# Interleaving the four quarters of TensorE in the small products of a chunked delta-rule attention

## The chip, the cores and the metric

One core of a Trainium2 chip runs the whole program. The metric is the device time of one execution in microseconds (us). The kernel before was timed in three executions; their median is the time before.

## What is computed

The reference runs three layers one after the other. The change touches only the first, a delta-rule attention over 4 batches, 8 heads, 768 tokens and 48 features:

```python
B, H, S, D = q.shape
k_n = k / (np.linalg.norm(k, axis=-1, keepdims=True) + 1e-06)
state = np.zeros((B, H, D, D), dtype=np.float32)
for t in range(S):
    kt, vt, bt = (k_n[:, :, t], v[:, :, t], beta[:, :, t, None])
    y[:, :, t] = np.einsum('bhd,bhde->bhe', q[:, :, t], state)
    v_old = np.einsum('bhde,bhd->bhe', state, kt)
    state = state + bt[:, :, :, None] * np.einsum('bhd,bhe->bhde', kt, vt - v_old)
```

Its output is the input of a Fourier mixing layer with a feed-forward part, and of a second mixing layer with sines and cosines. These two, the dense stage, follow the attention in the program and are the same in both kernels.

## The kernel before

**Chunks.** `attention` (line 84) cuts the 768 tokens into 12 chunks of 64 (`C = 64`, `NC = 12`) and solves each chunk with matrix products in place of the loop over tokens. There are 32 pairs of batch and head. They are held as `NG = 16` columns g on two halves of the 128 partitions: half h = 0 on partitions 0 to 63, h = 1 on 64 to 127. Group a = 0 is g 0 to 7 (batches 0 and 1), a = 1 is g 8 to 15.

**Quarters.** All these products are fp32 with at most 64 rows and 64 stationary columns, so that each uses one quarter of the 128x128 array: the row half is where its inputs lie, the column half is where its output lies. Keys and queries turned to features (`KQ`) lie on the row half r = g % 2, so a head with h and r uses the quarter of rows r and columns h. `STRAIGHT` lists the two quarters of the diagonal, (h, r) = (0, 0) and (1, 1); `CROSSED` the two off it (line 180). One fp32 product is two MATMUL records in the trace.

**The products of a chunk.** TensorE's program (lines 410 to 421) goes, for each c:
`predicted(c)`, keys times state (L346, 64 records); `corner(c, 0)` and `corner(c, 1)` (through the helper line L279, TT and Ab into a ring bank); `solve(c)` (L279, Yv and TT); half of `gram(c + 2)` (L318, 32 records); `hop(c, 1)` (L279, Yv and ET); the other half of `gram`; `hop(c, 2)`; `turn(c + 3)` (L299, transposes of K); `hop(c, 3)`; `outputs(c)`. The last one is the state product (L387, 64 records), queries times state (L396 for the crossed quarters, L403 for the straight ones, 64 records), and the product with PT (L279, 64 records). `pair` (line 277) issues its two halves on the two diagonal quarters; corner, solve, hop and the PT product all use it.

**The order inside a product.** In gram, predicted and the state product all straight tiles of the first bank come first, then the straight tiles of the second, then the crossed tiles of the first and of the second. Both quarters of one column half write the same partitions of a bank. A crossed group therefore waits, by a semaphore, for the straight group of its own bank (`s_gs`, `s_xs`, `s_ss`); the other bank's group lies in between. In queries times state the crossed tiles of both banks come first, then the straight tiles of bank 0, its PT product, the straight tiles of bank 1, its PT product (`s_oc`).

**Who waits for them.** ScalarE (lines 423 to 547, all its copies by the helper line L426) copies out of PSUM: gram into `Ab`, the turned keys into `KQ`, Y after each hop into `Yv` (each hop of group a waits for the copy of the hop before), the state into `Sv` (`grown`), the outputs into `Yo` (`output`), and builds the inverse `TT` (`spread` makes Ux, `placed` makes TT). Its order in a chunk is: Y copies and gram copies, `grown(c)`, `spread(c + 1)`, `output(c, 0)`, `placed(c + 1)`, `output(c, 1)`, `store(c)`. VectorE (lines 686 to 702) does `make_x` (L678, after `predicted`), `mask_e` for the two corners (L666), `blocks_in(c + 1)` (L598 to L617), `mask_p` for the first half of gram (L658), 14 elimination steps in two parts (L627 and L630) with `mask_p` for the second half between them, `scaled_u` (L639, Us), and `blocks_out` (L647, To), which ScalarE's `placed` turns into TT of the next chunk. Odd c have `norm` (L558) in VectorE's list, even c the 11 steps of `scale`.

**The ring.** Banks 0 to 2 are a ring: `take` (line 282) waits until the use three places earlier has been copied out. The uses of a chunk in order are two corners (E), four gram quarters (GP, u = 0 to 3), two transposes (T), two outputs (O). So GP with u = 3 waits for mask_p of u = 0, and the second transpose for mask_p of u = 2.

**Loads.** SyncE's queue loads v, q and k of later chunks (lines 239 to 244), behind `s_xe`, `s_O` and `s_S`. After the last chunk `last_store` writes the two output groups to X, group 0 on SyncE's queue and group 1 on ScalarE's; the dense stage begins when group 0 has landed.

Of the kernel before, what the change touches and what calls it, by code (L numbers as in the profile page):

```python
# [15 lines left out]
P = 128  # L16
# [67 lines left out]
def attention(nc, A, X, bank, block, sem, ident, preload):  # L84
    with ExitStack() as ph:
# [54 lines left out]
        s_xs, s_gs, s_ss, s_oc = sem("KS_straight"), sem("AP_straight"), sem("S_straight"), sem("QS_crossed")  # L140
        s_Y, s_ya, s_yd = sem("Y_product"), sem("Y_copied_first"), sem("Y_copied_second")
        s_warm = sem("root_table_loaded")
        s_S, s_se = sem("S_grown"), sem("S_copied")
        s_O, s_oe = sem("output_product"), sem("output_copied")
# [61 lines left out]
        def _(sp):  # L206
            def load_k(n):
                if there(n):
                    if n >= RK:
                        sp.wait_ge(s_S, 2 * (n - RK + 1))  # L210
                    sp.dma_start(Kb[:, n % RK, :, 0:D], A["k"][:, n]).then_inc(s_kd[n % RK], 16)
# [64 lines left out]
        def _(pe):  # L276
# [26 lines left out]
            def gram(n, parts):  # L303
# [4 lines left out]
                for tiles in (STRAIGHT, CROSSED):  # L308
                    for u in parts:
                        if tiles is STRAIGHT:  # L310
                            out = take("GP", n, u)
                        else:
                            out = ring("GP", n, u)
                            pe.wait_ge(s_gs, 4 * n + u + 1)
                        for m in (2 * u, 2 * u + 1):
                            for h, r in tiles:
                                j = 2 * m + r - 4 * u
                                mm = pe.matmul(out[half[h], j * P:(j + 1) * P], KQ[feat[r], n % RT, 0, m, h, :],  # L318
                                               KQ[feat[r], n % RT, :, m, h, :], start=True, stop=True, skip_group_check=True)
                        mm.then_inc(s_gs if tiles is STRAIGHT else s_gp, 1)  # L320
# [12 lines left out]
            def predicted(c):  # L333
# [4 lines left out]
                for tiles in (STRAIGHT, CROSSED):  # L338
                    for a in range(2):
                        if tiles is STRAIGHT:  # L340
                            pe.wait_ge(s_se, 2 * (c - 1) + a + 1)
                        else:
                            pe.wait_ge(s_xs, 2 * (c - 1) + a + 1)
                        for i, (h, g, m, r) in enumerate(heads(a, tiles)):
                            j = g - HG * a
                            mm = pe.matmul(chain(a)[half[h], j * D:(j + 1) * D], KQ[feat[r], c % RT, 0, m, h, :],  # L346
                                           Sv[feat[r], c % 2, 2 * m + h], start=tiles is STRAIGHT and i < 2, stop=True,
                                           skip_group_check=True)
                        mm.then_inc(s_xs if tiles is STRAIGHT else s_X, 1)
# [24 lines left out]
            def outputs(c):  # L374
# [4 lines left out]
                for tiles in (STRAIGHT, CROSSED):  # L379
                    for a in range(2):  # L380
                        if tiles is STRAIGHT:
                            pe.wait_ge((s_ya, s_yd)[a], 4 * c + 4)
                        else:
                            pe.wait_ge(s_ss, 2 * c + a + 1)
                        for i, (h, g, m, r) in enumerate(heads(a, tiles)):
                            j = 2 * (m - 4 * a) + h
                            mm = pe.matmul(state(a)[feat[r], j * D:(j + 1) * D], Kb[half[h], c % RK, g, 0:D],  # L387
                                           Yv[half[h], c % 2, g], start=c == 0 and tiles is STRAIGHT and i < 2, stop=True,
                                           skip_group_check=True)
# [1337 lines left out]
```

## Time and profile before

| | us |
|---|---|
| time before, median of 3 executions | 891.01 (888.12 to 897.99) |
| the profiled execution, its own time | 890.12 |
| span of its trace, first to last instruction | 888.0 |
| attention, 0 to 301.2 of the span | 301.2 |
| dense stage | 586.8 |
| mean granted clock of TensorE | 0.987 |

The span is what the trace covers; the 2.1 us around it are the start and the end of the program. Times in the trace count from its first instruction. PE is TensorE's matmuls, PEld its weight loads, DVE is VectorE, ACT ScalarE, SP SyncE.

### The profile page before, as it was taken

The numbers are of one execution on the slowest core, as the hardware profiler recorded it, in microseconds if no ns is written. First come the engines' busy times: TensorE is split into PE (matmuls) and PEld (weight loads), VectorE is DVE, ScalarE is ACT, GpSimd is POOL, SyncE is SP. The second block draws the span as 40 slices with busy tenths as digits, with TensorE's granted clock in tenths as the row PEclk, the third lists the DMA queues.
The fourth block names the chain that finished last, engine by engine and source line by source line (L and its number), as shares of the span: only waits on it lengthen the run. The fifth ranks groups of instructions, "written<-read, shape, count | busy, mean of one in ns | idle before, by whom it ended". The sixth has DMA issues, their size and how long they took to land.

```text
span 888.0 us, 24908 instructions
## 1 busy us (share of the span) xinstructions
PE 827.8 (93%) x11040; PEld 590.1 (66%) x11040; DVE 522.1 (59%) x1260; ACT 335.9 (38%) x659; POOL 126.4 (14%) x135
## 2 busy tenths in 40 slices
PE   5489898989999799999999999999999999999998
PEld 4479898989899555665566556665656666666664
DVE  5667777787866377362446243625554776867522
ACT  3356555555554225040314031603233453434311
POOL 4110111110000010120012001001221423323200
PEclk9989999999999899999999999999999999999999
DMA  8212533332211214101010101000000000000001
GB/s 196 54 49 47 126 75 72 75 76 55 58 39 39 74 28 146 41 1 54 1 29 26 54 1 44 12 1 1 1 1 1 1 28 10 27 19 27 28 27 54
DMA packets 60983, 37.69 MB, mean 42 GB/s; under 512 B 45641, under 2 KB 57292, under 8 KB 60876
## 3 DMA queue, kind: packets, MB, share of 16 engines
q1 hardware_dynamic: 52612, 30.95, 13.5%
q10 hardware_dynamic: 8264, 5.15, 2.2%
q8 instruction: 87, 1.43, 0.6%
q14 instruction: 20, 0.16, 0.1%
HBM read 26.65 MB, written 4.72 MB: 35 GB/s over the span
## 4 chain that ended last, share of the span: by engine, by line
PE 80%; DVE 10%; issue 4%; ACT 3%; DMA 2%; SPq 0%; ACTq 0%; DVEq 0%
PE bank L279 13%; PE bank L1038 5%; PE bank L1086 5%; PE bank L1040 5%; PE bank L1039 5%; PE bank L1085 5%; PE bank L1084 5%; PE bank L1022 3%; PE bank L1024 3%; PE bank L1023 3%; PE bank L318 3%; PE bank L972 2%; PE bank L346 2%; PE bank L978 2%; DVE hT_lo L1456 2%
## 5 line engine op out<-in xcount | busy, mean ns | idle before, releaser
L1204 ACT ACTIVATE hT_hi<-bank 128x384 f16<-128x384 f32 x96 | 46.7, 489 | 160.9 <-PE bank L1024 160.9
L1038 PE MATMUL bank<-wA,hT_hi 128*128 128x384 f16 x288 | 94.0, 326 | 2.8 <-DVE hT_lo L1456 2.8
L1456 DVE SCALAR_TENSOR_TENSOR hT_lo<-bank,hT_hi 128x384 f16<-128x384 f32 x96 | 53.1, 554 | 73.8 <-ACT hT_hi L1204 73.5
L1022 PE MATMUL bank<-unT,wA 128*128 128x384 f16 x288 | 93.9, 326 | 0.3 <-DVE hT_lo L1456 0.3
L1024 PE MATMUL bank<-unT,wA 128*128 128x384 f16 x288 | 93.9, 326 | 0.0
L1040 PE MATMUL bank<-wA,hT_lo 128*128 128x384 f16 x288 | 93.9, 326 | 0.0
L1023 PE MATMUL bank<-unT,wA 128*128 128x384 f16 x288 | 93.9, 326 | 0.0
L1039 PE MATMUL bank<-wA,hT_hi 128*128 128x384 f16 x288 | 93.9, 326 | 0.0
L279 PE MATMUL bank<-Yv,ET 64*64 64x48 f32 x2304 | 75.5, 220 | 6.0 <-issue 4.9
L279 PEld LDWEIGHTS bank<-Yv,ET 64*64 64x64 f32 x2304 | 71.4, 136 | 8.2 <-issue 6.2
L426 ACT ACTIVATE Yv<-bank,rows 128x384 f32<-128x384 f32 x72 | 40.5, 576 | 59.9 <-PE bank L279 59.8
L1464 DVE SCALAR_TENSOR_TENSOR X<-bank,X 128x384 f32<-128x384 f32 x24 | 13.4, 557 | 84.6 <-PE bank L1040 84.6
L318 PE MATMUL bank<-KQ 48*64 48x128 f32 x768 | 48.9, 304 | 5.6 <-issue 2.2
L279 PE MATMUL bank<-TT,Ab 64*64 64x64 f32 x768 | 30.7, 247 | 19.4 <-issue 19.4
L318 PEld LDWEIGHTS bank<-KQ 48*64 48x64 f32 x768 | 41.2, 149 | 9.2 <-DVE PT L658 2.7
L1084 PE MATMUL bank<-wt_hi,z_first 128*128 128x384 f16 x144 | 47.0, 326 | 0.0
L1086 PE MATMUL bank<-wt_hi,z_first 128*128 128x384 f16 x144 | 47.0, 326 | 0.0
L1086 PE MATMUL bank<-wt_hi,wA 128*128 128x384 f16 x144 | 47.0, 326 | 0.0
L1085 PE MATMUL bank<-wt_lo,wA 128*128 128x384 f16 x144 | 47.0, 326 | 0.0
L1084 PE MATMUL bank<-wt_hi,wA 128*128 128x384 f16 x144 | 46.9, 326 | 0.0
L1085 PE MATMUL bank<-wt_lo,z_first 128*128 128x384 f16 x144 | 46.9, 326 | 0.0
L929 POOL TENSOR_SCALAR fourier_temps<-fourier_temps 128x384 f32<-128x384 f32 x24 | 20.1, 837 | 165.4 <-DVE fourier_temps L1491 165.4
(202 smaller groups left out, 1716.7 us busy)
## 6 DMA issues: line engine op xcount, KB each, us to landing
Kb<-k_dram SPq DMA_DIRECT2D x12, 384.0 KB, 5.7
Vv<-v_dram SPq DMA_DIRECT2D x12, 384.0 KB, 4.0
z_first<-w_dram SPq DMA_DIRECT2D x8, 576.0 KB, 4.0
z_first<-wt_dram SPq DMA_DIRECT2D x8, 576.0 KB, 3.7
out_dram<-hT_hi SPq DMA_DIRECT2D x24, 192.0 KB, 1.8
KQ<-q_dram SPq DMA_DIRECT2D x44, 96.0 KB, 4.6
X<-Yo ACTq DMA_DIRECT2D x12, 192.0 KB
X<-Yo ACTq DMA_DIRECT2D x10, 189.0 KB
```

The costliest lines, as they stand in the source:

```text
L279: mm = pe.matmul(out[half[h]], a[half[h]], b[half[h]], start=first, stop=last, skip_group_check=True)
L318: mm = pe.matmul(out[half[h], j * P:(j + 1) * P], KQ[feat[r], n % RT, 0, m, h, :], KQ[feat[r], n % RT, :, m, h, :], start=True, stop=True, ...
L1022: pe.matmul(out, w1[0][:, k, cols], unT[0][:, k, :], start=(k == 0), stop=False)
L1023: pe.matmul(out, w1[0][:, k, cols], unT[1][:, k, :], start=False, stop=False)
L1024: mm = pe.matmul(out, w1[1][:, k, cols], unT[0][:, k, :], start=False, stop=(k == KD - 1))
L1038: pe.matmul(out, hT[0][:, f, cols], w2[0][:, f, :], start=(f == 0), stop=False)
L1039: pe.matmul(out, hT[0][:, f, cols], w2[1][:, f, :], start=False, stop=False)
L1040: mm = pe.matmul(out, hT[1][:, f, cols], w2[0][:, f, :], start=False, stop=(f == KF - 1))
L1084: pe.matmul(out, zh, wt[0][:, c, t, cols], start=first, stop=False)
L1085: pe.matmul(out, zh, wt[1][:, c, t, cols], start=False, stop=False)
L1086: mm = pe.matmul(out, zl, wt[0][:, c, t, cols], start=False, stop=last)
L1456: dve.scalar_tensor_tensor(hT[1][:, f, :], bank[3 + m % 3][:, 0:TG * P], 0.0, hT[0][:, f, :], ALU.max, ALU.subtract).then_inc(s_hl, 1)
```

## The change

The products on four quarters are issued in another order, with other semaphore counts. `alternating` takes two tiles of one list, then two of the other.

- gram: step 0 issues the straight tiles of the first bank of the half alternating with the crossed tiles of the second; step 1 waits for the end of step 0 and issues the other two sets in the same way. Both ring banks are taken before the first product. One semaphore count at the end of a step stands for both banks.
- predicted and the state product: the same with banks 4 and 5, 6 and 7. predicted waits for both state copies before it starts, the state product for both Y copies.
- queries times state: step 0 is the crossed tiles of bank 0 alternating with the straight ones of bank 1; step 1, after a wait (`s_oc`), the reverse; after another wait (`s_oq`, new) the two PT products follow, bank 0, then bank 1.
- The readers of these products (ScalarE's gram and state copies, VectorE's make_x, SyncE's loads of k) wait for the common count.

```diff
+        def alternating(one, other):
+            return [t for i in range(0, len(one), 2) for t in (*one[i:i + 2], *other[i:i + 2])]
...
-                for tiles in (STRAIGHT, CROSSED):
-                    for u in parts:
-                        if tiles is STRAIGHT:
-                            out = take("GP", n, u)
-                        else:
-                            out = ring("GP", n, u)
-                            pe.wait_ge(s_gs, 4 * n + u + 1)
...
+                first, second = parts
+                out = {first: take("GP", n, first), second: take("GP", n, second)}
+                for step in range(2):
+                    kinds = {first: (STRAIGHT, CROSSED)[step], second: (CROSSED, STRAIGHT)[step]}
+                    if step:
+                        pe.wait_ge(s_gs, 2 * n + first // 2 + 1)
+                    tiles = alternating(*[[(u, h, r, m) for m in (2 * u, 2 * u + 1) for h, r in kinds[u]] for u in parts])
+                    for u, h, r, m in tiles:
...
+                    mm.then_inc(s_gp if step else s_gs, 1)
...
+                pe.wait_ge(s_se, 2 * c)
+                for step in range(2):
+                    if step:
+                        pe.wait_ge(s_xs, c)
+                    for i, (h, g, m, r) in enumerate(alternating(heads(0, (STRAIGHT, CROSSED)[step]),
+                                                                 heads(1, (CROSSED, STRAIGHT)[step]))):
...
+                    mm.then_inc(s_X if step else s_xs, 1)
...
+                for step in range(2):
                     for a in range(2):
-                        if tiles is STRAIGHT:
+                        if step:
+                            pe.wait_ge(s_ss, c + 1)
+                        else:
                             pe.wait_ge((s_ya, s_yd)[a], 4 * c + 4)
...
+                    mm.then_inc(s_S if step else s_ss, 1)
...
                 if c:
-                    for a in range(2):
-                        for i, (h, g, m, r) in enumerate(heads(a, CROSSED)):
+                    for step in range(2):
+                        if step:
+                            pe.wait_ge(s_oc, c)
+                        for i, (h, g, m, r) in enumerate(alternating(heads(0, (CROSSED, STRAIGHT)[step]),
+                                                                     heads(1, (STRAIGHT, CROSSED)[step]))):
...
+                        mm.then_inc(s_oc if not step else s_oq, 1)
+                    pe.wait_ge(s_oq, c)
                 for a in range(2):
-                    if c:
-                        pe.wait_ge(s_oc, 2 * (c - 1) + a + 1)
-                        for h, g, m, r in heads(a, STRAIGHT):
...
-                    act.wait_ge(s_gp, 4 * n + u + 1)
+                    act.wait_ge(s_gp, 2 * n + u // 2 + 1)
...
-                    act.wait_ge(s_S, 2 * c + a + 1)
+                    act.wait_ge(s_S, c + 1)
...
-                        dve.wait_ge(s_X, 2 * (c - 1) + a + 1)
+                        dve.wait_ge(s_X, c)
```

## Rows read from the trace of the kernel before

**Rows 1.** The page: busy time of each engine.
```profile
PE 827.8 (93%) x11040; PEld 590.1 (66%) x11040; DVE 522.1 (59%) x1260; ACT 335.9 (38%) x659; POOL 126.4 (14%) x135
```
**Rows 2.** Busy time by stretch: chunk 5, and VectorE's list in it.
```profile
155.10:176.30 21.20, 20.19 (x648) 19.57 (x649) 15.77 (x48) 12.96 (x26) 3.04 (x2) 1.00 0.36 78
...
157.20:172.20 15.00, 14.23 (x451) 13.71 (x449) 13.80 (x44) 9.02 (x19) 3.04 (x2) 1.00 0.42 89
```
**Rows 3.** The timeline around chunk 5's corner: start, duration, engine, line, count, idle before.
```profile
152.27 1.85 PE L346 MATMUL bank<-Sv,KQ 48*64 48x48 f32 x64
152.73 2.27 ACT L426 ACTIVATE TT<-To,rows 128x512 f32<-128x512 f32 x2 [0.40 <-DVE To L647]
...
155.10 2.08 PE L279 MATMUL bank<-TT,Ab 64*64 64x64 f32 x64 [0.98 <-issue]
...
157.22 0.69 DVE L666 TENSOR_TENSOR ET<-bank,mE 128x512 f32<-128x512 f32 x1 [0.24 <-PE bank L279]
```
**Rows 4.** Groups of instructions, 60 to 300 us: the corner products of chunks 1 to 11.
```profile
L279 PE MATMUL bank<-TT,Ab 64*64 64x64 f32 x704 | 27.1, 241 | 10.6 <-issue 10.6
```
**Rows 5.** Waits of VectorE, 60 to 300 us: total, times, longest.
```profile
DVE PT L658 <- ACT Ab L426: 2.0, 3, 0.9
```
**Rows 6.** TensorE's timeline: the state product of chunk 5.
```profile
168.87 0.53 PE L387 MATMUL bank<-Yv,Kb 64*48 64x48 f32 x16
169.63 1.19 PE L387 MATMUL bank<-Yv,Kb 64*48 64x48 f32 x48 [0.23 <-ACT Yv L426]
```
**Rows 7.** TensorE's timeline: crossed (L396) meets straight (L403), queries times state, chunk 5.
```profile
171.47 0.22 PE L403 MATMUL bank<-Sv,KQ 48*64 48x48 f32 x1
171.47 0.22 PE L396 MATMUL bank<-Sv,KQ 48*64 48x48 f32 x1
...
171.48 0.22 PE L396 MATMUL bank<-Sv,KQ 48*64 48x48 f32 x1
171.53 0.22 PE L403 MATMUL bank<-Sv,KQ 48*64 48x48 f32 x1
```
**Rows 8.** TensorE's timeline: 26 of the 32 gram records, first half, chunk 5.
```profile
158.84 1.47 PE L318 MATMUL bank<-KQ 48*64 48x128 f32 x26
```
**Rows 9.** Timeline: corners of chunks 1, 7 and 11, and VectorE's second mask_e.
```profile
62.70 3.68 PE L279 MATMUL bank<-TT,Ab 64*64 64x64 f32 x64 [3.96 <-issue]
...
66.42 0.69 DVE L666 TENSOR_TENSOR ET<-bank,mE 128x512 f32<-128x512 f32 x1 [1.01 <-PE bank L279]
...
199.45 3.12 PE L279 MATMUL bank<-TT,Ab 64*64 64x64 f32 x64 [1.53 <-issue]
...
202.61 0.69 DVE L666 TENSOR_TENSOR ET<-bank,mE 128x512 f32<-128x512 f32 x1 [1.02 <-PE bank L279]
...
284.01 2.08 PE L279 MATMUL bank<-TT,Ab 64*64 64x64 f32 x64 [1.20 <-issue]
```
**Rows 10.** Busy time by stretch after corner 7: the number after POOL's count is TensorE's granted clock.
```profile
199.45:203.40 3.95, 3.95 (x85) 3.95 (x87) 1.48 (x3) 0.28 (x1) 0.98 (x1) 0.59 0.88 222
```
**Rows 11.** Timeline: the first gram product, before chunk 0.
```profile
8.90 5.55 PE L318 MATMUL bank<-KQ 48*64 48x128 f32 x64 [0.69 <-ACT KQ L426]
...
12.10 0.38 ACT L426 ACTIVATE Ab<-bank 128x256 f32<-128x256 f32 x1 [0.47 <-PE bank L318]
...
12.52 0.42 DVE L658 TENSOR_TENSOR PT<-bank,mP 128x256 f32<-128x256 f32 x1 [0.43 <-ACT Ab L426]
```
**Rows 12.** Timeline: chunk 9, second gram half, and its first output copy.
```profile
252.80 0.75 DVE L658 TENSOR_TENSOR PT<-bank,mP 128x256 f32<-128x256 f32 x2
...
253.03 1.47 PE L318 MATMUL bank<-KQ 48*64 48x128 f32 x26
...
263.22 0.49 ACT L426 ACTIVATE Yo<-bank 128x384 f32<-128x384 f32 x1 [0.87 <-PE bank L279]
```
**Rows 13.** Timeline: chunk 4, hop 1 after a halt of TensorE.
```profile
140.22 0.73 PE L279 MATMUL bank<-Yv,ET 64*64 64x48 f32 x19 [2.56 <-issue]
```

More of the change, by code:

```diff
@@ L337, in predicted @@
                 pe.wait_ge(s_yd, 4 * c)
-                for tiles in (STRAIGHT, CROSSED):
-                    for a in range(2):
-                        if tiles is STRAIGHT:
[L341 to L349, printed above, removed]
+                pe.wait_ge(s_se, 2 * c)
[4 more added lines that the diff above has]
+                                                                 heads(1, (CROSSED, STRAIGHT)[step]))):
+                        a, j = g // HG, g % HG
+                        mm = pe.matmul(chain(a)[half[h], j * D:(j + 1) * D], KQ[feat[r], c % RT, 0, m, h, :],
+                                       Sv[feat[r], c % 2, 2 * m + h], start=not step and i < 4, stop=True, skip_group_check=True)
+                    mm.then_inc(s_X if step else s_xs, 1)
             def solve(c):
@@ L378, in outputs @@
                     pe.wait_ge(s_zs, 2)
-                for tiles in (STRAIGHT, CROSSED):
+                for step in range(2):
                     for a in range(2):
-                        if tiles is STRAIGHT:
+                        if step:
+                            pe.wait_ge(s_ss, c + 1)
+                        else:
                             pe.wait_ge((s_ya, s_yd)[a], 4 * c + 4)
[L383 to L389, printed above, removed]
-                        mm.then_inc(s_ss if tiles is STRAIGHT else s_S, 1)
+                    for i, (h, g, m, r) in enumerate(alternating(heads(0, (STRAIGHT, CROSSED)[step]),
+                                                                 heads(1, (CROSSED, STRAIGHT)[step]))):
+                        a, j = g // HG, 2 * (m % 4) + h
+                        mm = pe.matmul(state(a)[feat[r], j * D:(j + 1) * D], Kb[half[h], c % RK, g, 0:D],
+                                       Yv[half[h], c % 2, g], start=c == 0 and not step and i < 4, stop=True,
+                                       skip_group_check=True)
+                    mm.then_inc(s_S if step else s_ss, 1)
                 pe.wait_ge(s_pt, 4 * c + 4)
@@ L393, in outputs @@
                 if c:
-                    for a in range(2):
-                        for i, (h, g, m, r) in enumerate(heads(a, CROSSED)):
+                    for step in range(2):
[3 more added lines that the diff above has]
+                                                                     heads(1, (STRAIGHT, CROSSED)[step]))):
+                            a = g // HG
                             mm = pe.matmul(out[a][half[h], g - HG * a], KQ[feat[r], c % RT, 1, m, h, :],
-                                           Sv[feat[r], c % 2, 2 * m + h], start=i < 2, stop=False, skip_group_check=True)
-                        mm.then_inc(s_oc, 1)
+                                           Sv[feat[r], c % 2, 2 * m + h], start=not step and i < 4, stop=False,
+                                           skip_group_check=True)
+                        mm.then_inc(s_oc if not step else s_oq, 1)
+                    pe.wait_ge(s_oq, c)
                 for a in range(2):
-                    if c:
-                        pe.wait_ge(s_oc, 2 * (c - 1) + a + 1)
-                        for h, g, m, r in heads(a, STRAIGHT):
-                            pe.matmul(out[a][half[h], g - HG * a], KQ[feat[r], c % RT, 1, m, h, :],
-                                      Sv[feat[r], c % 2, 2 * m + h], start=False, stop=False, skip_group_check=True)
                     for j in range(HG):
```

14 lines of the change are left out of this document (6 added, 8 removed).

## The prediction

> **What bounds the kernel now.** I read the page first. TensorE is busy 93% of the span [rows 1], which looks like the bound, but its records overlap and busy is not full. So I cut the attention into chunks with the view of busy time by stretch. Chunk 5 takes 21.20 us; TensorE is busy 20.19 of it, VectorE only 15.77 [rows 2]. The timeline then says who releases whom. The corner of chunk 5 starts at 155.10, after 0.98 us of idle time that the view puts down to "issue". ScalarE's second half of TT ended at 152.73 + 2.27 = 155.00, and the keys-times-state product (L346) at 152.27 + 1.85 = 154.12 [rows 3]. TT is what the corner waited for. I compared the same two ends in all chunks from 1 to 11: each corner starts about 0.1 us after TT, and TensorE had been idle before it for 3.96, 0.24, 0.57, 0.24, 0.98, 0.25, 1.53, 0.0, 1.67, 0.0 and 1.20 us. Together that is the 10.6 us of the group row [rows 4]. TT comes from VectorE's list: from the second mask_e at 157.22 [rows 3] to the end of Us VectorE works 13.80 of 15.00 us, and what is missing are gaps of 20 to 40 ns between small dependent steps [rows 2]. In this stretch it hardly waits for a product of TensorE: 2.0 us in three waits on gram copies over all chunks [rows 5]. The loop that sets the pace is therefore corner, mask_e, inverse on VectorE, Ux, To, TT, next corner. Of TensorE it holds the corner alone, and the change does not touch that.
>
> **What four quarters give.** The first state group, 16 records on two quarters, takes 0.53 us with a last record of 0.205: (0.53 - 0.205) / 15 = 22 ns a record, 43 to 45 a pair [rows 6]. For L346 it is (1.85 - 0.22) / 63 = 26 a record, 52 a pair [rows 3]; for gram (1.47 - 0.27) / 25 = 48 a record [rows 8], a pair without overlap about 109. Where the crossed and the straight group meet now, four records start within 10 ns (the line left out is the first once more), with the same 0.22 us each, and the next follows 60 ns later [rows 7]. So four quarters start four records in the time of two, at least in a burst of eight.
> The Trainium skill speaks against this, page "TensorE: Matmul & The Clock Gate", Part 3, "What overlaps and what doesn't": weight loads overlap with running matmuls only where the row group differs. In the state product the new order goes rows 0, 1, 1, 0, so neighbours share one. By that rule the pair rate would stay, and this is a rival below. The interleaved rows have both quarters of each row half in flight at once [rows 7], so the trace does not bear the rule out for a burst.
>
> **The new drains.** Each step 1 now waits for the whole of step 0, with nothing in between: last start + 0.205 to 0.22 + about 0.065 (the copy of Y ends 0.05 to 0.07 before the next record throughout). A step of 32 records lasts 7 turns of 52 ns, 0.37 to its last start.
> State product, from the second Y copy: 0.325 + 0.27 + 0.325 + 0.045 = 0.96, where the 48 records took (1.19 - 0.205) + 0.04 = 1.02 until the next product [rows 6]: 0.06 saved. That the first 16 no longer run ahead of the second copy costs nothing more. Queries times state: two steps and two drains, 1.31 until the first PT product, where three groups took 1.22. So PT of bank 0 starts 0.09 later, less the 0.06. With PT unchanged the whole is 3.17 against 3.56: 0.39 saved. L346: 0.37 + 0.285 + 0.37 + 0.22 = 1.25 against 1.85 [rows 3]: 0.60 saved. Each gram half ends 0.5 earlier (1.28 against 1.80), but the next hop needs the diagonal quarters, which came free early in the old order; it starts only 0.14 sooner, and both copies start within 0.1 of before.
> TensorE thus reaches the end of L346 about 1.05 us sooner per chunk, up to 1.3 where the gram halves count. None of it is on the loop: TT ends when it ended, and the corner with it. The state copies on ScalarE start 0.3 later; Us is 0.8 behind them in chunk 5, so Ux is not held up.
>
> **What reaches the loop.** (1) Before chunk 0 TensorE runs at half clock. The first gram half now ends both banks at 8.90 + 0.66 + 0.55 + 0.66 + 0.47 = 11.24. The second copy moves from 12.10 to 11.67 and mask_p and all behind it from 12.52 with it [rows 11]: -0.4. Between 0 and -0.43; I take -0.4, since VectorE's list follows without a gap.
> (2) In the chunks where VectorE waits for a gram copy (2 and 4, 0.9 us each, behind halts like the 2.56 us of chunk 4 with every semaphore long there [rows 5, 13]) the second copy of the half comes 0.12 sooner: -0.25 in all, between 0 and -2.0.
> (3) take of u = 3 now stands before all of the second gram half, and waits for mask_p of u = 0. In chunk 9 that mask ends at about 253.22, while TensorE started at 253.03 and needed u = 3 only later [rows 12]. The half, hop 2 and all after it move 0.1 later; the output copy at 263.22 stands before TT on ScalarE [rows 12] and moves TT: +0.15. Between 0 and +0.5.
> (4) After chunk 11 the dense stage waits for output group 0: +0.03.
> Sum of the four: -0.5 us. The work saved is 12 us, and it turns into idle time before the corners.
>
> **What the idle time does.** The granted clock has two levels here. Corner 7 followed 1.53 us of idle time and the next 3.95 us ran at a mean of 0.59, most of them at 1.2 GHz [rows 9, 10]; its second mask_e came at +3.16 where chunk 5's came at +2.12: 1.04 us on the loop. Corner 1 followed 3.96 us and paid 3.72 - 2.12 = 1.60 [rows 3, 9]. Corner 11, after 1.20 us, ran at full clock with a corner of 2.08 us [rows 9], and so did chunk 5's after 0.98. The halt of 2.56 us [rows 13] was followed by no drop, so length alone does not decide. The new idle times, old + 1.05 to 1.3: chunks 2, 4 and 6 about 1.3 to 1.5; 3 about 1.75; 5 about 2.1; 11 about 2.3; 8 and 10 about 0.8, since L346 ended with TT there; 1, 7 and 9, which drop already, 2.7 and more. I count the three of 1.3 to 1.5 at a half each, as they lie between 1.20 (no drop) and 1.53 (drop), and 3, 5 and 11 in full: 4.5 drops. The price of one is between 0 (it sets in behind the corner) and 1.60; I take the middle, 0.8. That gives +3.6.
> Sum against the profiled execution: 890.1 - 0.5 + 3.6 = 893.2. That execution is 0.9 under the median of the runs shown; I leave this out, as the drops scatter by more.
>
> **Rivals.**
> A, idle time without more drops: all as above, without the last term: 890.1 - 0.5 = 889.6. For it: 2.56 us of halt without a drop [rows 13]. Against it: 1.53 with one [rows 9].
> B, drops at nearly every corner: the six named corners at 1.60 each, 9.6: 899.2. It decides as soon as idle time over 1.2 is enough. Slower than before.
> C, quarters don't keep four in flight beyond a burst, so the change doesn't do what it says: a step of 32 lasts 16 turns of 52 ns, 0.83, and every drain comes on top. L346 would take 0.83 + 0.285 + 0.83 + 0.2 = 2.15 instead of 1.85, the state product 0.3 more, queries times state 0.9 more, the gram halves 0.2: 1.7 a chunk, less the idle time before the corners, on average 0.65: 10 chunks, +10, less about 2 for the drops at 7 and 9 that go: 898.
> D, TensorE is the bound after all, as the 93% suggest: 10 chunks by 1.05 and 1.5 at both ends: 878. The TT ends [rows 3, 4] speak against it.
>
> **Chances.** Forecast 0.47, A 0.31, B 0.10, C 0.08, D 0.04. The range reaches to A and B less their outer ends and holds the scatter of the runs before: 886.5 to 900. The likeliest case alone spans 890.5 to 897. A difference of 1%, 8.9 us, is about what a measurement of this kernel can tell from no change. Faster by that only in D: 0.04. Slower by that (over 899.9): half of B and a part of C and of long drops, 0.08. Within: 0.88.
>
> **What would show it.** L346 would take 1.2 to 1.3 us instead of 1.85; the L387 stretch about 1.2. TT would still end 0.1 before each corner, and chunks without a drop would keep their length (chunk 5's 21.2) within 0.2. The corner group's idle time [rows 4] would grow from 10.6 to about 20 us; corners of 3.0 us and more, three now, would be five to nine; the mean granted clock would fall under 0.987. TensorE's busy time would fall by some 10 us, with no shorter attention stage. It would be wrong if a chunk became shorter than its VectorE list allows, which would mean that TensorE was in the loop; if L346 kept 1.85 or more (C); or if corners of 2.08 stood behind idle times of 2 us throughout (A).

## The result and the profile after

The changed kernel takes 905.43 us, the median of four executions (903.27 to 908.34), beside 891.56 for the kernel before: a ratio of 1.0161, 95% interval 1.0119 to 1.0204. In a later batch it was timed again (after_again, below): 908.87 us, ratio 1.0175 (1.0139 to 1.0210). The forecast was 893.2 us with a range up to 900.0, so it was wrong. Two later executions, one of only_gram at 978.29 us and one of loads_late at 912.55 us, ran in a slower state and are left out of the ratios and means below. The profiled execution took 903.27 us, its span 901.3 us, its mean granted clock 0.973 (before 0.987). Of the 13.3 us that the span grew, 10.1 lie before corner 11 (284.01 before, 294.12 after) and 3.2 behind it.

The engines' busy time on the page, beside [rows 1]:
```profile
PE 821.5 (91%) x11040; PEld 571.0 (63%) x11040; DVE 523.3 (58%) x1260; ACT 333.6 (37%) x659; POOL 126.5 (14%) x135
```
TensorE's busy time fell by 6.3 us, VectorE's and ScalarE's hardly moved. No engine has more work; the time went into waiting and into stretches at the lower clock.

Line numbers have moved by 3 or 4 in the changed kernel. In the rows below L283 is the helper of corner, solve, hop and the PT product, L321 gram, L348 keys times state, L389 the state product, L402 queries times state, L429 all copies of ScalarE; L642 is Us, L650 To, L661 mask_p. In the runs further down they can lie a few lines lower again. A halt is idle time of TensorE for which the profile shows no semaphore; a drain is the time between the last record of step 0 and the first of step 1.

Busy time by stretch (us, then PE, PEld, DVE, ACT and POOL busy, the granted clock, DMA share, GB/s), chunks 5, 6 and 7 and a part of chunk 6:
```profile
155.31:177.44 22.13, 18.90 (x648) 17.29 (x649) 16.70 (x48) 12.80 (x26) 2.94 (x2) 1.00 0.32 75
177.44:205.54 28.10, 23.71 (x649) 21.69 (x649) 18.10 (x58) 12.92 (x25) 2.94 (x2) 0.82 0.26 59
205.54:229.52 23.98, 20.04 (x648) 18.37 (x650) 16.71 (x48) 12.98 (x26) 1.48 (x1) 0.94 0.23 53
185.70:195.90 10.20, 10.11 (x158) 9.29 (x156) 6.95 (x27) 5.08 (x10) 2.94 (x2) 0.50 0.02 5
```
Chunk 5 at full clock takes 22.13 us where it took 21.20 [rows 2]. Chunk 6 takes 28.10, 4.95 more than before, and 10.2 us of it run at 0.50, the lower level of 1.2 GHz. That stretch follows a halt of 2.16 us and lies in the hops, where the prediction had looked for no drop. Over 60 to 300 us the half-clock stretches add up to 17.1 us before, and to 34.1 and 35.9 us in the two traces of the changed kernel (the second is after_again, below).

TensorE's timeline in chunk 5, beside [rows 3, 6]:
```profile
170.85 0.57 PE L389 MATMUL bank<-Yv,Kb 64*48 64x48 f32 x32 [0.68 <-ACT Yv L429]
...
171.59 0.57 PE L389 MATMUL bank<-Yv,Kb 64*48 64x48 f32 x31 [0.17 <-PE bank L389]
...
172.00 1.42 PE L402 MATMUL bank<-Sv,KQ 48*64 48x48 f32 x63
...
173.50 1.42 PE L283 MATMUL bank<-Yv,PT 64*64 64x48 f32 x41
...
175.77 0.27 PE L348 MATMUL bank<-Sv,KQ 48*64 48x48 f32 x3
...
175.87 1.42 PE L348 MATMUL bank<-Sv,KQ 48*64 48x48 f32 x61
```
The change does what it says, at a smaller size. A step of 32 records takes 0.57 us in the state product, keys times state takes 175.77 to 177.29, 1.52 us in place of 1.85. And the state product now begins after 0.68 us of idle time, because it needs both Y copies; before it waited 0.23 us with 16 records already done. ScalarE's second Y copy and its two state copies in the same chunk, before and after:
```profile
169.09 0.49 ACT L426 ACTIVATE Yv<-bank 128x384 f32<-128x384 f32 x1 [0.44 <-PE bank L279]
170.47 0.89 ACT L426 ACTIVATE Sv<-bank 128x384 f32<-128x384 f32 x2 [0.77 <-PE bank L387]
```
```profile
170.22 0.49 ACT L429 ACTIVATE Yv<-bank 128x384 f32<-128x384 f32 x1 [0.44 <-PE bank L283]
172.23 0.87 ACT L429 ACTIVATE Sv<-bank 128x384 f32<-128x384 f32 x2 [1.40 <-PE bank L389]
```
From the end of the Y copy to the end of the state copies it is 1.78 us before and 2.39 us after. These 0.61 us come ahead of Ux in ScalarE's list.

The groups of the products, 60 to 300 us, beside [rows 4]:
```profile
L283 PE MATMUL bank<-TT,Ab 64*64 64x64 f32 x704 | 29.2, 252 | 12.2 <-issue 12.1
L321 PE MATMUL bank<-KQ 48*64 48x128 f32 x576 | 26.0, 290 | 4.1 <-DVE PT L661 2.4
...
L389 PE MATMUL bank<-Yv,Kb 64*48 64x48 f32 x640 | 11.5, 208 | 8.5 <-ACT Yv L429 6.8 <-PE bank L389 1.7
```
Idle time before the corners grew from 10.6 to 12.2 us, not to 20. The new idle time stands before the state product (6.8 where the kernel before waited 2.5, and 1.7 between its steps) and before gram, which waits for mask_p (2.4; no such wait before).

Who waits for whom on the pacing loop, 60 to 300 us (total, times, longest), before:
```profile
DVE To L647 <- ACT Ux L426: 10.9, 11, 1.1
...
ACT Ux L426 <- DVE Us L639: 12.8, 9, 2.3
ACT Sv L426 <- PE bank L387: 8.4, 10, 0.9
```
and after:
```profile
DVE To L650 <- ACT Ux L429: 13.8, 11, 2.4
DVE PT L661 <- ACT Ab L429: 2.8, 2, 2.5
...
ACT Sv L429 <- PE bank L389: 14.7, 10, 1.5
ACT Ux L429 <- DVE Us L642: 6.4, 6, 2.2
```
These rows show what turned. ScalarE used to stand ready for Us with 12.8 us to spare; now it has 6.4, and it waits 14.7 in place of 8.4 us for the state. VectorE's wait for Ux, which in a chunk without trouble is 1.0 us, rises up to 2.4.

The timeline of chunk 6, corner at 177.44, shows all of it in one place:
```profile
178.88 2.36 SPq L230 DMA_DIRECT2D KQ<-q_dram  x4
...
181.29 0.47 SPq L215 DMA_DIRECT2D Kb<-k_dram  x1
...
185.18 2.95 PE L283 MATMUL bank<-Yv,ET 64*64 64x48 f32 x58 [2.16 <-issue]
...
190.81 0.76 DVE L661 TENSOR_TENSOR PT<-bank,mP 128x256 f32<-128x256 f32 x2 [2.49 <-ACT Ab L429]
...
198.44 0.58 PE L389 MATMUL bank<-Yv,Kb 64*48 64x48 f32 x32 [0.68 <-ACT Yv L429]
198.50 0.59 DVE L642 TENSOR_TENSOR Us<-bank,cT 128x256 f32<-128x256 f32 x1
...
199.82 0.87 ACT L429 ACTIVATE Sv<-bank 128x384 f32<-128x384 f32 x2 [1.52 <-PE bank L389]
200.58 0.91 ACT L429 ACTIVATE Ux<-Us,rows 128x256 f32<-128x256 f32 x2
...
201.51 0.71 DVE L650 STREAM_TRANSPOSE To<-Ux 128x512 f32<-128x512 f32 x1 [2.43 <-ACT Ux L429]
...
202.80 0.49 ACT L429 ACTIVATE Yo<-bank 128x384 f32<-128x384 f32 x1 [1.32 <-PE bank L283]
203.19 2.25 ACT L429 ACTIVATE TT<-To,rows 128x512 f32<-128x512 f32 x2
```
TensorE halts for 2.16 us in hop 1 with no semaphore to wait for, while q and k are being loaded. The half-clock stretch begins at 185.7. VectorE waits 2.49 us for the second gram half, the hops end late, and the state product starts 21.00 us after the corner (13.77 in chunk 5 before). Us ends at 199.09, but ScalarE's two state copies stand before Ux in its list, so Ux starts 1.49 us late; then To ends at 202.22, but Yo stands before TT, so TT starts 0.97 late. In such a chunk TensorE's products have come into the loop.

### The profile page after: what moved, and what is told of

It is laid out like the page before. It is cut to its first block, busy times and chain, and to the rows that moved or that the text cites. A ratio compares the mean times of both kernels' runs of the same rounds, so it can differ in the third digit from the quotient of the medians.

```text
span 901.3 us, 24954 instructions
## 1 busy us (share of the span) xinstructions
PE 821.5 (91%) x11040; PEld 571.0 (63%) x11040; DVE 523.3 (58%) x1260; ACT 333.6 (37%) x659; POOL 126.5 (14%) x135
## 3 DMA queue, kind: packets, MB, share of 16 engines
q8 instruction: 87, 1.43, 0.7%
## 4 chain that ended last, share of the span: by engine, by line
PE 78%; DVE 12%; issue 5%; ACT 3%; DMA 1%; ACTq 1%; SPq 0%; DVEq 0%
PE bank L283 13%; PE bank L1041 5%; PE bank L1089 5%; PE bank L1087 5%; PE bank L1043 5%; PE bank L1088 5%; PE bank L1042 5%; PE bank L1025 3%; PE bank L1027 3%; PE bank L1026 3%; PE bank L321 3%; PE bank L975 2%; DVE hT_lo L1459 2%; PE bank L981 2%; PE bank L348 2%
## 5 line engine op out<-in xcount | busy, mean ns | idle before, releaser
L283 PE MATMUL bank<-Yv,ET 64*64 64x48 f32 x2304 | 77.8, 224 | 6.2 <-issue 5.4
L283 PEld LDWEIGHTS bank<-Yv,ET 64*64 64x64 f32 x2304 | 75.8, 141 | 8.5 <-issue 6.8
L429 ACT ACTIVATE Yv<-bank,rows 128x384 f32<-128x384 f32 x72 | 40.7, 578 | 66.5 <-PE bank L283 66.5
L283 PE MATMUL bank<-TT,Ab 64*64 64x64 f32 x768 | 32.9, 257 | 20.9 <-issue 20.8
L321 PE MATMUL bank<-KQ 48*64 48x128 f32 x768 | 37.7, 312 | 11.8 <-DVE PT L661 7.7
L283 PEld LDWEIGHTS bank<-TT,Ab 64*64 64x64 f32 x768 | 31.4, 171 | 22.3 <-issue 22.3
```

The costliest lines, as they stand in the source:

```text
L283: mm = pe.matmul(out[half[h]], a[half[h]], b[half[h]], start=first, stop=last, skip_group_check=True)
L321: mm = pe.matmul(out[u][half[h], j * P:(j + 1) * P], KQ[feat[r], n % RT, 0, m, h, :], KQ[feat[r], n % RT, :, m, h, :], start=True, stop=Tr ...
```

## The experiments

Beside the median, two numbers are given for a kernel: the mean over its executions, and its half-clock time, 2 x (1 - mean granted clock) x time, which is what an execution spent at the lower level. Before has 23 to 25 us of it in the means of the batches, the changed kernel 52.1 (four executions) and 55.1 (after_again). Over the executions of one kernel the time goes with it: before 0.36 us per us (32 executions, r 0.75), only_state 0.34 (r 0.94), only_gram 0.30 (0.93), few_loads 0.31 (0.96), after_again 0.34 (0.94). Others lie further off: all_but_state 0.08 (0.65, six executions), only_keys 0.22 (0.86), only_queries 0.51 (0.89), and before in a later batch 0.48 (0.84). I use 0.35; with 0.22 to 0.51 in its place every clock share below is smaller or larger by up to a half. In each batch the kernels ran on one chip; between batches the chip can differ, so there the ratios are the safer comparison.

**One part alone** (only_gram, only_keys, only_state, only_queries). The changed kernel with a switch for each product; off restores the old order and the old waits.
```diff
+GRAM, KEYS, STATE, QUERIES = True, False, False, False   # only_gram; the others alike
```


> Only the gram product is changed; the other three are issued as before. Main theory (common waits): the second gram half waits for mask_p of u = 0 and both copies wait for the common count, but Ux and TT of ScalarE are hardly touched, so 1 to 3 us over before (ratio 1.001 to 1.004). If the whole loss came from the second gram half (and the loads and vector work that follow it), this kernel alone would show most of the 13.9 us: ratio 1.010 or more. If all is chance in where the clock drops fall, each single part lies anywhere within 1.5% of before, without order.

> Only keys times state is changed; it waits for both state copies, and make_x for the end of the whole product. Main theory: no reader on the pacing loop is delayed, the product is about 0.3 us shorter per chunk and the idle before the corners grows by as much: within 0.3% of before. If clock drops follow the saved TensorE time wherever it is saved, one to two more drops: ratio 1.002 to 1.004.

> Only the state product is changed: it waits for both Y copies and both state copies wait for its end. Main theory: this is the costliest part. Ux follows the second state copy on ScalarE, and output 0 follows Ux, so Ux starts up to 0.3 to 1 us after Us and TT after To in several chunks: 4 to 9 us, ratio 1.004 to 1.010. If the loss comes from the gram part or from VectorE's conflict with POOL, this kernel lies within 0.2% of before.

> Only queries times state is changed; both PT products come after its second step, so output 0 is ready later (PT product of bank 0 starts at 1.5 after the start of queries times state in the changed kernel, as against 1.2 before). Main theory: output 0, and TT behind it on ScalarE, come 0.3 us later in the chunks where TT is held: 1 to 4 us, ratio 1.001 to 1.004. If ScalarE's order is not what costs, within 0.2% of before.

| kernel | median us | ratio to before (95%) | half-clock us |
|---|---|---|---|
| only_gram | 899.38 | 1.0071 (1.0042 to 1.0101) | 40.7 |
| only_keys | 897.28 | 1.0059 (1.0037 to 1.0081) | 36.3 |
| only_state | 895.60 | 1.0055 (1.0026 to 1.0085) | 25.5 |
| only_queries | 894.10 | 1.0039 (1.0007 to 1.0070) | 26.2 |

My theory held for no more than the order of size. All four cost, keys times state too, which delays no reader on the pacing loop; together they are 2.2%, more than the whole change. No single part is the cause. gram and keys come with 13 to 18 us more at half clock, state and queries with 2 to 3 us. That points to at least two mechanisms.

**Fewer bytes loaded** (few_loads, few_loads_before): the later chunks compute with old data.
```diff
+few = slice(0, NG if n < RK else 1)
-sp.dma_start(Kb[:, n % RK, :, 0:D], A["k"][:, n])
+sp.dma_start(Kb[:, n % RK, few, 0:D], A["k"][:, n, few])
```


> The changed kernel with the loads of v, q and k after the first filling of their buffers cut to a sliver each (one column of 16 for v and k, one of 8 for q), so the later chunks compute with old data; every instruction and wait stays. Theory of the halts: TensorE's halts of 1.2 to 2.2 us without a semaphore in the hops come while these loads run, and each brings a half-clock stretch. Then both go: no gap over 1 us without a releaser after chunk 2, no half-clock stretch that begins 7 to 10 us after a corner, half-clock time 10 to 20 us less than the 49 of the changed kernel, 8 to 11 us faster: 894 to 898 us. Theory of the common waits alone: the halts cost nothing on the path, within 2 us of the changed kernel (903 to 907).

> The kernel before with the same loads cut in the same way. It shows what the change costs when halts play no part. If the change costs mostly by halts and the clock, the changed kernel with few loads lies within 3 us of this one (ratio under 1.004) and this one gains 2 to 4 us on before (its halts were 1.56, 0.76, 2.56, 0.54, 1.07 and 0.65 us). If the common waits cost by themselves, 6 us or more stay between the two (ratio 1.007 or more).


Measured: 894.12 us (1.0037, 1.0006 to 1.0068) and 891.20 (0.9998, 0.9972 to 1.0023). The changed kernel came down from 1.0161 and 1.0175, which is 11 to 12 us; the kernel before gained nothing. So most of what the change costs, it costs only while these loads run. The hops at the same place, chunk 4, by stretch in the changed kernel and in few_loads, then hop 1 of few_loads in its timeline:
```profile
137.40:140.40 3.00, 1.32 (x47) 1.20 (x47) 2.65 (x13) 0.58 (x1) 0.00 (x0) 1.00 0.67 136
```
```profile
137.20:140.20 3.00, 2.81 (x91) 2.48 (x88) 2.65 (x13) 1.45 (x4) 1.47 (x1) 1.00 0.04 8
```
```profile
136.82 1.51 PE L286 MATMUL bank<-Yv,ET 64*64 64x48 f32 x46
138.44 1.41 PE L324 MATMUL bank<-KQ 48*64 48x128 f32 x32
139.68 2.02 PE L286 MATMUL bank<-Yv,ET 64*64 64x48 f32 x64
```
TensorE was busy 1.32 of 3 us with the DMA engines at 0.67, and 2.81 of 3 with them at 0.04. No halt over 0.3 us is left in the hops of chunks 2 to 8 of either kernel, so the halts there come with these loads. Outside the hops few_loads still has six of 0.39 to 0.82 us (four in the PT product, one in queries times state, one in a corner), few_loads_before none. The two have the same half-clock time (32.2 and 32.5 us, means 894.6 and 891.4), so the 3.2 us between them are what the change costs beside the clock when the hops have no halts. ScalarE's time to spare before Ux shows it, few_loads and then few_loads_before:
```profile
ACT Ux L432 <- DVE Us L645: 9.6, 8, 2.2
```
```profile
ACT Ux L429 <- DVE Us L642: 18.7, 10, 2.9
```
Against my expectation, half-clock time in few_loads_before rose from 24 to 32.5 us: TensorE was done sooner and stood idle 2.2 us before corners 3, 5, 7 and 9 of the profiled run. A half-clock stretch sets in at each of the four (108.7, 153.1, 200.9 and 245.2 us). The clock fell after idle time here too; taking the halts away moved it.

**What the halts are.** The kept traces answer this. The page of the changed kernel lists a DMA queue that brings instructions:
```profile
q8 instruction: 87, 1.43, 0.7%
```
Its 87 packets have 16,384 bytes each, and TensorE has 22,333 records in this trace, weight loads and waits counted: 256.7 a packet. I numbered TensorE's records in order of start. In the 18 kept traces there are 125 halts of 0.3 us or more between corner 0 and 300 us, leaving out the idle time before a corner, where TensorE waits for TT. All 125 stand at a record whose number leaves 193, 194 or 195 when divided by 256, whatever the product (hop, gram, PT product, queries times state, solve, corner), and all 125 end 1.19 to 1.71 us after a packet of this queue has landed. So in a halt TensorE waits for its own next instructions. The 2.16 us in chunk 6 are one case: TensorE stops at 183.02, the packet lands at 183.8, TensorE goes on at 185.18. That the loads of q, k and v make the packets late is the likely reading of few_loads, where the halts in the hops are gone (whether the loads also cost in another way, no run separates); the six that it keeps show that the changed kernel can also reach the end of its instructions without them.

**Steps without alternation** (one_then_other): the same steps, drains and waits.
```diff
-return [t for i in range(0, len(one), 2) for t in (*one[i:i + 2], *other[i:i + 2])]
+return [*one, *other]
```


> The changed kernel with its steps, drains and common waits, but in each step all tiles of one bank and then all of the other, so that only two quarters are in flight for most of it. Each of the four products is some 0.2 to 0.4 us longer than in the changed kernel, about as long as before. Theory of the common waits: the time stays within 3 us of the changed kernel (902 to 908). If it is the interleaving itself that costs (shorter products, more idle, a lower clock), it comes back to within 3 us of before (889 to 894).


Here the sums of the second bank were not started afresh in each chunk, which changes values and adds or removes no instruction. Measured 908.86 us, 1.0195 (1.0136 to 1.0255). So the whole loss is there without the interleaving, which makes no difference that four executions can tell; the loss is in the steps and waits around it. Its half-clock time is 38.2 us, less than the 52.1 of the changed kernel, so by the slope it loses more beside the clock.

**Filler** (filler): matmuls of no use in the idle time.
```diff
+for _ in range(count):
+    pe.matmul(bank[6][:, 3 * P:4 * P], ident[:], ident[:], start=False, stop=True)
```


> The changed kernel with matmuls of no use in TensorE's idle: two of 128x128 before each state product (its 0.68 us wait for Yv) and six ahead of the corners of chunks 1, 3 and 9 (idle 3.5, 2.3 and 2.5 us). If the clock falls because of these idles, the stretches at 62.8, 107.2 and 253.9 go and the time falls by 3 to 5 us (900 to 902). If it falls because of the halts in the hops, which filler can't reach, no more than 1.5 us is gained; and if the fillers delay the state product in chunks without that idle, up to 2 us are lost.


Measured 906.67 us, 1.0166 (1.0112 to 1.0219): nothing gained. Half-clock time fell to 39.8 us from 52.1, and the slope of 0.35 would make 4.3 us of that; they did not come. Two filler matmuls stand before every state product, where a chunk with a halt has no time to give, and the trace has 14 halts of 0.3 us or more, 12.2 us in all, where the two traces of the changed kernel have 4 and 7, 6.6 and 8.9 us. The experiment doesn't separate these effects, and it doesn't bear the clock's share out.

**Loads of q and k later** (loads_late, loads_late_before).
```diff
+if 0 <= c < NC - 3:
+    sp.wait_ge(s_S, c + 1)
 load_q(c + 3 if c + 3 > 2 else -1)
```


> The changed kernel with the loads of q and k held on SyncE's queue until the state product of the chunk is done, some 16 us after the corner in place of at the corner; v is loaded as before. Same work and same output. If the halts of TensorE in the hops follow the loads, they leave the hops (no gap over 1 us without a releaser 4 to 12 us after a corner), and may turn up 16 us or more after it instead. Theory of halts and clock: half-clock time falls from about 52 us to 30 or less and the time to 893 to 900. If the halts don't follow the loads, or what follows the state product is as tender as the hops, within 3 us of the changed kernel's 905.

> The kernel before with the same loads held in the same way. Its halts cost next to nothing (few loads: 891.2 against 892.5), so 0 to 3 us are gained; the changed kernel with late loads should lie 3 to 4 us above this one (what the common waits cost when the halts are out). A loss of over 2 us would say that halts behind the state product, close to the corner, are worse than in the hops.


Measured: 906.90 us (1.0144, 1.0100 to 1.0187) and 892.88 (1.0007, 0.9983 to 1.0031). A miss. Halts of 1.03 to 2.03 us stayed in the hops of chunks 3 and 4: v is still loaded at the corner, and the held loads run on into the next chunk. Its half-clock time was 43.1 us. Which of the three loads does it was not tried, nor whether the amount or the moment matters more.

**GpSimd's scaling of v later** (pool_late, pool_late_before).
```diff
+if n:
+    pool.wait_ge(s_iv, STEPS * n + 2)
 by = ms[:, (n // 2) % 2, (n % 2) * NG:(n % 2 + 1) * NG]
```


> The changed kernel with GpSimd's scaling of v held until VectorE has done blocks_in of the same chunk. In chunks 3, 5 and 7 VectorE's multiplies of blocks_in took 1.2 to 1.6 us in place of 0.5 while that scaling ran. If this conflict is part of the change's cost, PT of u = 0 comes 6.65 after the corner in all full-clock chunks and 1 to 4 us are gained (901 to 904); if it is only shifted onto mask_p or the elimination steps, or VectorE has slack there, nothing (904 to 907).

> The kernel before with the same hold on GpSimd. There the conflict fell into chunks 3 and 7 (1.22 and 1.07 us): up to 2 us are gained, 889 to 891. If the changed kernel gains 2 us or more over what this one gains, the conflict is a part of the change's cost.


Measured: 901.40 us (1.0125, 1.0083 to 1.0168) and 885.02 (0.9926, 0.9899 to 0.9953). The conflict is real; chunk 5 of the changed kernel shows it, a multiply of 0.35 us taking 1.55 while GpSimd's runs:
```profile
159.99 1.48 POOL L270 TENSOR_TENSOR Vv<-Vv,ms 128x768 f32<-128x768 f32 x1 [14.21 <-DMA Vv<-v_dram]
160.06 1.55 DVE L612 TENSOR_SCALAR Rb<-Tt,rows 128x256 f32<-128x256 f32 x1
```
But the kernel before gains 6.8 us in the mean (892.4 to 885.6) by its removal, and the changed one, at 1.0125 against 1.0161 and 1.0175, not clearly anything, as the intervals overlap. The distance between the two kernels did not shrink, so the conflict is not what the change costs. Why so little comes out in pool_late can be seen in its chunk 5:
```profile
171.48 0.59 DVE L644 TENSOR_TENSOR Us<-bank,cT 128x256 f32<-128x256 f32 x1
173.49 0.57 PE L391 MATMUL bank<-Yv,Kb 64*48 64x48 f32 x32 [0.69 <-ACT Yv L431]
...
174.87 0.87 ACT L431 ACTIVATE Sv<-bank 128x384 f32<-128x384 f32 x2 [1.40 <-PE bank L391]
175.63 0.90 ACT L431 ACTIVATE Ux<-Us,rows 128x256 f32<-128x256 f32 x2
```
Us is there at 172.07 and Ux starts at 175.63. VectorE is 3.56 us ahead and the state product sets the pace. pool_late_before is the fastest kernel of the study, 0.74% under the kernel before and 2.3% under the changed one.

**Whose wait** (readers_common, takes_early, both on the kernel before), and the changed kernel with the old state product (all_but_state) and as it is (after_again).
```diff
-act.wait_ge(s_S, 2 * c + a + 1)
+act.wait_ge(s_S, 2 * c + 2)        # readers_common; gram copies and make_x alike
...
-pe.wait_ge((s_ya, s_yd)[a], 4 * c + 4)
+pe.wait_ge(s_ya, 4 * c + 4)        # takes_early; both s_se before predicted,
+pe.wait_ge(s_yd, 4 * c + 4)        # both ring banks before a gram half
```


> The kernel before, TensorE's program untouched; only the readers wait as in the changed kernel: ScalarE's copies of gram for both quarters of a half, its two state copies for the end of the whole state product, VectorE's make_x for the end of keys times state. If the cost of the change lies in what its readers wait for, this kernel shows most of it (900 to 906). If it lies in what TensorE itself waits for, 891 to 894.

> The kernel before with only TensorE's own waits moved ahead as in the changed kernel: both ring banks of a gram half are taken before its first product (so u = 3 waits for mask_p of u = 0 ahead of u = 2 too), keys times state waits for both state copies, the state product for both Y copies. Readers and order of tiles as before. If the cost lies in what TensorE waits for, 897 to 906; if in the readers' waits, 891 to 894. If both kernels stay near before, the cost needs the two together or the shorter products with their drains.

> The changed kernel with the state product alone put back to the old order and waits. Theory that the late state product and its common count (state copies end 2.25 us after it starts, and it starts 0.68 us after hop 3) is the tender place once a halt has struck: 3 to 7 us gained (899 to 902). If the four parts cost alike because each only adds to half-clock time, 2 to 4 us (902 to 904). If the product isn't it, 905 to 907.

> The changed kernel once more, for a second trace and more executions on one chip with the others. Over the executions the mean time should follow half-clock time with 0.3 to 0.4 us per us; half-clock time 45 to 58 us, median 903 to 908. In the second trace state copies should again end after Us in at least three chunks, those with a halt and a half-clock stretch in the hops.

| kernel | median us | ratio to before (95%) | mean us | half-clock us |
|---|---|---|---|---|
| before, same batch | 891.89 | | 892.2 | 24.8 |
| readers_common | 890.86 | 0.9996 (0.9969 to 1.0023) | 892.0 | 25.7 |
| takes_early | 898.21 | 1.0061 (1.0034 to 1.0089) | 897.8 | 29.6 |
| all_but_state | 899.17 | 1.0073 (1.0045 to 1.0100) | 899.3 | 42.9 |
| after_again | 908.87 | 1.0175 (1.0139 to 1.0210) | 908.4 | 55.1 |

This settles a part. What the readers wait for costs nothing when it alone is changed. What TensorE itself waits for earlier costs 5.5 us in its old order (means 897.8 and 892.2), of which 0.35 x (29.6 - 24.8) = 1.7 are clock. That is a third of the 16.2 us between before and after_again in this batch. The rest appears only with the steps: one_then_other has it without the interleaving. The drains between the steps were never put into the kernel before alone, so it stays open how much of the rest is theirs and how much comes from several parts together. Hop 1 and the state product of chunk 5 in takes_early have the look of the changed kernel:
```profile
163.53 2.59 PE L279 MATMUL bank<-Yv,ET 64*64 64x48 f32 x44 [2.82 <-issue]
...
174.64 1.54 PE L390 MATMUL bank<-Yv,Kb 64*48 64x48 f32 x64 [0.68 <-ACT Yv L429]
...
177.56 0.71 DVE L650 STREAM_TRANSPOSE To<-Ux 128x512 f32<-128x512 f32 x1 [2.10 <-ACT Ux L429]
```
And the state product alone put back gains 9.1 us in the mean, more than the 3 to 7 expected: 0.35 x (55.1 - 42.9) = 4.3 of clock, 4.8 beside it. Alone it cost 5.1 (only_state), in the company of the other three it costs 9.

The second trace of the changed kernel repeats the first, with one thing more: halts of 1.58, 2.10 and 2.71 us stand in the hops of chunks 4, 5 and 6 with a half-clock stretch behind each, and Ux starts 1.09, 0.23, 3.33, 0.85, 1.08 and 1.06 us behind Us in chunks 3, 4, 5, 6, 7 and 9. Chunks 3 and 7 have no halt in the hops. There TensorE waited 1.23 us for mask_p ahead of the second gram half, the wait that the change has moved forward, and half-clock stretches set in behind it, at 117.3 and 219.8 us:
```profile
116.50 1.83 PE L321 MATMUL bank<-KQ 48*64 48x128 f32 x32 [1.23 <-DVE PT L661]
```

## Why the prediction was wrong

**What was right.** The loop that sets the pace was read rightly for a chunk without a halt, and the change puts no work on it: between few_loads and few_loads_before lie 3.2 us and no more. Four quarters do stay in flight, so rival C, with L346 at 2.15, fell: it is 1.52. That goes against what the prediction drew from the rule of the Trainium skill, page "TensorE: Matmul & The Clock Gate", Part 3, "What overlaps and what doesn't": neighbours that share a row half ran at 0.57 us for 32 records, (0.57 - 0.20) / 31 = 12 ns a start, where two quarters needed 22 [rows 6]. Rival D, TensorE as the bound throughout, fell too. More time at the lower clock, the direction of that term, was right; where it lies and how much it is were not (below). Rivals A and B put the clock at the corners as well and missed: A has no more drops, B one at nearly every corner.

**The lead of TensorE (1.05 us a chunk).** Too large. Keys times state saved 0.33 in place of 0.60; a step of 32 took 0.57 to 0.74 us and the drains 0.1 to 0.17 each. From the end of the second Y copy to the end of the next keys times state it took 6.48 us before (chunks 2, 4, 5, 6 and 8), and 6.11 to 6.64 after: 0.37 gained at best, where the terms for this stretch come to 1.05 (0.06 + 0.39 + 0.60). The idle time before corners grew by 1.6 us in all, where I had 10. And I had written that the 16 records that no longer run ahead of the second Y copy cost "nothing more". They do: in few_loads the state product of chunk 2 ends 15.64 us after the corner and the second state copy 16.57, in few_loads_before 15.43 and 15.97.

**"Us is 0.8 behind them in chunk 5, so Ux is not held up".** This is the first of the two steps that failed; the term of the clock below is the other. I read the slack from one chunk at full clock with a halt of 0.54 us. In chunks with a half-clock stretch in the hops the state product starts 2.6 to 7.2 us later than the 14.3 us after the corner that chunks 2, 4 and 8 of few_loads show. Then no slack covers the 0.61 us that its copies lost against the second Y copy, and they delay Ux: in chunk 6 they are a part of its 1.49 us, and the lateness of the hops is the rest. I had seen the halts and asked only whether the clock dropped after them, not what stood behind them in ScalarE's list. Output 0 before TT is the same trap; I counted it for chunk 9 alone.

**take of u = 3 (+0.15).** TensorE waited 0.54 us for it in chunk 2 and 1.43 in chunk 7, and 1.23 in chunks 3 and 7 of the second trace, there both times with a half-clock stretch behind it; takes_early, which has this wait and the two for both copies, costs 5.5 us.

**The idle time and the clock (+3.6).** Wrong in place and too small. I counted 4.5 more drops of 0.8 us at corners, and five to nine corners of 3.0 us and more. There are four and three of these in the two traces, from chunk 1 on, where three were before. Measured are about 30 us more at half clock, 0.35 x 30 = 10.6 us (7 to 15 with the other slopes). Of the eleven stretches that begin between 100 and 260 us in the two traces of the changed kernel, seven begin in the hops, 7 to 10 us behind a corner: five right after a halt, two after the wait for mask_p. The kernel before could have told me. Its stretch at 94.4 us begins in chunk 2 right behind this halt, while I looked for drops at corners alone and took the halt of 2.56 us, which has none behind it, for the rule:
```profile
94.26 2.02 PE L318 MATMUL bank<-KQ 48*64 48x128 f32 x20 [1.56 <-issue]
```
By the batch of after_again the account is: 16.2 us in all, 10.6 by half-clock time, 5.6 beside it; takes_early alone has 3.8 of the latter. This split rests on the slope over executions, and two runs don't follow it: filler has 12 us less at half clock and no gain, few_loads_before 8 us more and no loss. It is not shown that the clock is the first cause in every chunk: a late chunk also makes TensorE idle, and the two feed each other. No experiment held the clock still.

**The small terms.** The second mask_p came 0.17 to 0.34 us sooner before chunk 0 (12.52 before, 12.35 and 12.18 after), but corner 0 starts at 38.10 before and at 38.40 and 38.10 after, so the -0.4 did not arrive. Waits for a gram copy grew from 2.0 to 2.8 us where I had -0.25.

**The dense stage.** 3.2 us were lost behind corner 11, where the prediction had +0.03, and 2.0 in the second trace. After 302.6 before, 6.8 us ran at half clock, after 312.0 in the changed kernel 13.7. This differs from execution to execution (6.8 in only_gram, 13.7 in few_loads_before), and I leave it open whether the change has a part in it.

## What to carry to other kernels

Before work is regrouped so that one count serves two banks, ask of each wait that moves ahead what ran in its shadow, and measure slack in the worst chunk of the trace, not in a typical one; halts and a lower clock eat the slack first, and only then do waits that looked free cost time. An order of instructions that saves 0.4 us a chunk on an engine that is not the bound gained nothing here, and the steps around it cost 14 to 16 us. Where an engine halts with no semaphore to wait for, count its records between halts: a fixed number points to its instructions. And look at what runs beside the engine that sets the pace: moving one multiply of GpSimd brought the kernel before 0.74%.

## What the runs showed that I had not expected

TensorE's halts are waits for its own instructions, one packet for every 256 records, and loads that TensorE doesn't wait for can make them late: taking 16 columns of these loads down to one (one of 8 for q) removed the halts in the hops. Time and half-clock time go together over executions, so that about half of the variance of the kernel before goes with the clock (r 0.75 over 32 executions). And the four parts, each alone, cost 6.9, 4.9, 5.1 and 3.9 us in the means, 21 together, where the whole costs 14 to 16: the parts don't add.
